# Memory product by heads, moved to the front of the next round, and a new order of the scores

### What is the reference?

```python
# attention with a memory, for every head
scores = q @ k.T / 8, causally masked;  a = softmax(scores)
local   = a @ v
q_p     = phi(q)                                  # phi(x) = x + 1 for x > 0, else exp(x)
mem_out = (q_p @ M_prev) / (q_p @ z_prev + 1e-6)  # the memory product, 64 + 1 columns
g       = sigmoid(beta)
x       = g * mem_out + (1 - g) * local           # 1152 x 512
# a dense layer: h = x @ w_in, clipped square, @ w_out
# a mixture of 8 experts, one expert a token, capacity 288
```

### What does the change do?

Every memory product is made one head at a time, in 64 rows of the array and 65 columns, with each head's results in a PSUM bank of its own; the zeros in mz are gone, and so is their memset. The product of a pair whose round is neither the first nor the last moves from the end of its round to the next round, behind the first two turned groups and in front of the scores. The scores of rounds three to eight go in the order 3, 1, 2, 0 in place of 3, 2, 0, 1. VectorE does turn_q ahead of scale_memory in place of behind it, and ScalarE does copy_x ahead of its two first copies of turned probabilities. The products of the first and the last pair stay where they were, at the end of their rounds, but also go by heads.

```diff
--- before.py
+++ after.py
@@ -433,8 +433,7 @@
         NPT = 7
         NPA = 3
         NPV = NPT - NPA
-        MSTEP = 171
-        assert 2 * MSTEP + 2 * MW <= 512 <= 3 * MSTEP and (NT - 1) * MSTEP + 2 * MW <= 1024
+        assert NT * MW <= 512
 
         def pt_index(j, g):
 
@@ -452,10 +451,9 @@
 
             return probT[:, :, q0:q0 + NFULL * KSTEP].rearrange("p h (c w) -> p h c w", w=KSTEP)[:, :, 0:c, 0:n]
 
-        def mem_bank(i):
-
-            return bank_b[:, 0:NT * MSTEP].rearrange("p (t w) -> p t w", w=MSTEP)[:, :, 0:2 * MW].rearrange(
-                "p t (h w) -> p t h w", w=MW)
+        def mem_bank():
+
+            return bank_b[:, :].rearrange("p (h c) -> p h c", h=2)[:, :, 0:NT * MW].rearrange("p h (t w) -> p t h w", w=MW)
 
         def chunks(eng, body):
 
@@ -1010,11 +1008,11 @@
                 if r == 1:
                     exp_s(0, 4)
                     guard_sums(0, 1)
+                if r > 1:
+                    copy_x(r - 2)
                 if r > 0:
                     copy_pt(r - 1, 0)
                     copy_pt(r - 1, 1)
-                if r > 1:
-                    copy_x(r - 2)
                 if r == NPAIR - 2:
                     x_hi_part(0)
                 if r < NPAIR:
@@ -1212,8 +1210,6 @@
             for h in range(2):
                 for g in range(2):
                     dve.memset(of_head[D * h:D * h + D, g:g + 1], float(g == h)).then_inc(s_zero, 1)
-            for h in range(2):
-                dve.memset(mz[D * h:D * h + D, :, 1 - h, :], 0.0).then_inc(s_pads, 1)
             for n in range(2):
                 dve.memset(qpT[n][:, S:NT * P], 0.0).then_inc(s_pads, 1)
 
@@ -1266,7 +1262,7 @@
 
             def row_max(i, u, heads=(0, 1)):
 
-                dve.wait_ge(s_s, 4 * i + (2, 3, 2, 1, 4)[u])
+                dve.wait_ge(s_s, 4 * i + ((2, 3, 2, 1, 4) if i < 2 else (3, 2, 3, 1, 4))[u])
                 for h in heads:
                     c = COLS[u][h]
                     if i > 0:
@@ -1298,13 +1294,13 @@
             def scale_memory(i):
 
                 dve.wait_ge(s_nm, i + 1)
-                dve.scalar_tensor_tensor(out=nrm[:, :, :], in0=mem_bank(i)[:, :, :, D], scalar=1e-6,
+                dve.scalar_tensor_tensor(out=nrm[:, :, :], in0=mem_bank()[:, :, :, D], scalar=1e-6,
                                          in1=gate_inv[:, 2 * i:2 * i + 2].unsqueeze(1).to_broadcast([P, NT, 2]),
                                          op0=ALU.add, op1=ALU.mult).then_inc(s_nr, 1)
                 dve.wait_ge(s_nr, 2 * i + 1)
                 dve.reciprocal(nrm[:, :, :], nrm[:, :, :]).then_inc(s_nr, 1)
                 dve.wait_ge(s_nr, 2 * i + 2)
-                dve.tensor_tensor(mem[i % 2][:, :, :, :], mem_bank(i)[:, :, :, 0:D],
+                dve.tensor_tensor(mem[i % 2][:, :, :, :], mem_bank()[:, :, :, 0:D],
                                   nrm[:, :, :].unsqueeze(3).to_broadcast([P, NT, 2, D]), ALU.mult).then_inc(s_mn, 1)
 
             def phi(n):
@@ -1348,10 +1344,10 @@
                 j = r - 1
                 if r == 1:
                     row_factor(0, 1)
+                if 1 < r < NPAIR - 1:
+                    turn_q(r + 1)
                 if r > 1:
                     scale_memory(r - 1)
-                if 1 < r < NPAIR - 1:
-                    turn_q(r + 1)
                 if r < NPAIR:
                     row_max(r, 3)
                     if r == 1:
@@ -1902,10 +1898,13 @@
                 if i == 0:
                     pe.wait_ge(s_m, 32)
                     pe.wait_ge(s_zc, 2)
-                    pe.wait_ge(s_pads, 7)
+                    pe.wait_ge(s_pads, 5)
                 pe.wait_ge(s_mx, NMX * i + 8)
                 for t in range(NT):
-                    last = pe.matmul(mem_bank(i)[:, t, :, :], qpT[i % 2][:, t * P:(t + 1) * P], mz[:, i, :, :], start=True, stop=True)
+                    for h in range(2):
+                        part = slice(D * h, D * h + D)
+                        last = pe.matmul(mem_bank()[:, t, h, :], qpT[i % 2][part, t * P:(t + 1) * P], mz[part, i, h, :],
+                                         start=True, stop=True)
                 last.then_inc(s_nm, 1)
 
             def add_memory(j):
@@ -2130,7 +2129,13 @@
                 if r > 0:
                     turn_prob(j, 0)
                     turn_prob(j, 1)
-                if r < NPAIR:
+                if 1 < r < NPAIR:
+                    memory(j)
+                    scores(r, 3)
+                    scores(r, 1)
+                    scores(r, 2)
+                    scores(r, 0)
+                elif r < NPAIR:
                     scores(r, 3)
                     scores(r, 2)
                     scores(r, 0)
@@ -2167,7 +2172,7 @@
                 if r == 0:
                     turn_k()
                     turn_tails(1)
-                if r < NPAIR:
+                if r in (0, NPAIR - 1):
                     memory(r)
 
             def chunk(c, first):
```

### What did one profiled run look like?

The page is one execution under the profiler, slowest core; times in us unless marked ns, Lnnn a source line. Parts: engine busy times, 40 slices in busy tenths (PEclk is TensorE's granted clock), DMA queues, the critical chain, the costliest instruction groups (busy, mean ns, idle before and its releaser), DMA issues.

```text
span 288.1 us, 6562 instructions
## 1 busy us (share of the span) xinstructions
PE 280.6 (97%) x2459; PEld 240.1 (83%) x2459; DVE 203.8 (71%) x547; ACT 155.8 (54%) x346; POOL 134.6 (47%) x155
## 2 busy tenths in 40 slices
PE   7999999999999999999999999999999999999992
PEld 6766776677678988888899998989898989899972
DVE  6889998988967278697886567885687655677040
ACT  1998977978976144645554246244625354760020
POOL 5797999999989100290776002101421133300022
PEclk9999999999999999999999999999999999999999
DMA  9999999964467500000000163952302400876902
GB/s 162 159 222 228 199 181 207 233 126 157 143 185 186 163 0 2 0 2 0 2 0 2 27 97 55 394 199 45 61 9 43 74 11 0 315 270 231 351 36 62
DMA packets 80327, 34.87 MB, mean 121 GB/s; under 512 B 71793, under 2 KB 71801, under 8 KB 79780
## 3 DMA queue, kind: packets, MB, share of 16 engines
q1 hardware_dynamic: 77604, 33.14, 46.1%
q10 hardware_dynamic: 2416, 0.59, 1.2%
q0 software_dynamic: 272, 0.67, 0.7%
HBM read 28.46 MB, written 6.01 MB: 120 GB/s over the span
## 4 chain that ended last, share of the span: by engine, by line
PE 96%; DVE 2%; POOL 1%; issue 1%; POOLq 0%
PE bank_a L1974 18%; PE bank_b L1974 18%; PE bank_out L1930 6%; PE bank_b L2035 5%; PE bank_pt L2035 5%; PE bank_pt L1884 4%; PE bank_b L1908 3%; PE bank_a L1820 3%; PE bank_b L2240 2%; PE bank_a L2240 2%; PE bank_a L2250 2%; PE bank_b L2250 2%; PE bank_out L2007 2%; PE bank_b L1820 2%; PE bank_a L1815 2%; PE bank_out L1927 2%
## 5 line engine op out<-in xcount | busy, mean ns | idle before, releaser
L769 POOL TENSOR_SCALAR prob<-prob,rl,gate_loc 128x512 f32<-128x512 f32 (+3 forms) x64 | 40.7, 652 | 3.7 <-DVE rl L1320 3.2
L1974 PE MATMUL bank_a<-x_hi,win_hi 128*128 128x288 f32 (+2 forms) x128 | 39.2, 306 | 0.0
L1974 PE MATMUL bank_b<-x_hi,win_hi 128*128 128x288 f32 (+2 forms) x128 | 38.4, 300 | 0.0
L1061 ACT ACTIVATE g_raw<-bank_a,biases 128x576 f32<-128x576 f32 (+2 forms) x16 | 11.9, 742 | 48.5 <-DVE sq L1409 48.5
L1974 PE MATMUL bank_b<-x_hi,win_lo 128*128 128x288 f32 (+2 forms) x128 | 37.8, 295 | 0.0
L1974 PE MATMUL bank_a<-x_hi,win_lo 128*128 128x288 f32 (+2 forms) x128 | 37.8, 295 | 0.0
L1974 PE MATMUL bank_b<-x_lo,win_hi 128*128 128x288 f32 (+2 forms) x128 | 37.7, 295 | 0.0
L1974 PE MATMUL bank_a<-x_lo,win_hi 128*128 128x288 f32 (+2 forms) x128 | 37.7, 295 | 0.0
L974 ACT ACTIVATE prob<-prob,negmax 128x512 f32<-128x512 f32 (+3 forms) x64 | 35.2, 552 | 4.4 <-DVE negmax L1278 4.2
L798 POOL TENSOR_TENSOR x_lo<-xT,x_hi 128x1152 fp32r<-128x1152 f32 (+2 forms) x4 | 10.7, 2664 | 49.7 <-ACT x_hi L998 49.7
L1416 DVE TENSOR_TENSOR g_raw<-g_raw,sq 128x576 f32<-128x576 f32 (+2 forms) x32 | 30.6, 958 | 1.0 <-ACT sq L1062 0.8
(11 more groups left out here) (322 smaller groups left out, 763.5 us busy)
## 6 DMA issues: line engine op xcount, KB each, us to landing
w_sb<-in_moe_w_dram SPq DMA_DIRECT2D x6, 2048.0 KB, 11.3
win_raw<-in_moe_w_in_dram SPq DMA_DIRECT2D x4, 1024.0 KB, 6.0
wout<-in_moe_w_out_dram SPq DMA_DIRECT2D x4, 1024.0 KB, 5.9
out_dram<-zero_row SPq DMA_DIRECT2D x8, 288.0 KB
x_d<-x_rows SPq DMA_DIRECT2D x32, 72.0 KB, 2.0
v_sb<-in_v_dram SPq DMA_DIRECT2D x16, 128.0 KB, 2.7
qn<-in_q_dram SPq DMA_DIRECT2D x24, 72.0 KB, 5.5
kn<-in_k_dram SPq DMA_DIRECT2D x24, 72.0 KB, 3.3
```

The source lines that it names most:

```text
L769: pool.tensor_scalar(prob[u][:, h, :], prob[u][:, h, :], rl[:, c:c + 1], gate_loc[:, 2 * j + h:2 * j + h + 1], ALU.mult, ALU.mult).then_in ...
L1061: act.activation(g_raw[:, 2 * d:2 * d + 2, 0:w], h_bank(d, w), ACT.Relu, bias=biases[:, 1:2]).then_inc(s_re, 1)
L1974: last = pe.matmul(h_bank(d, WIDTHS[c])[:, t, :], w[:, m, f:f + P], x_part(x, c)[:, m, :], start=(m == 0 and n == 0), stop=(m == KT - 1 an ...
```

### What were the times without the change?

| what | value |
|---|---|
| median of 3 runs | 289.1 us (288.94 to 289.25) |
| the profiled execution | 289.8 us, span 288.1 us, mean granted clock 0.999 |
| busy share of the span | PE 97%, PEld 83%, DVE 71%, ACT 54%, POOL 47% |
| chain that ended last | PE 96%, DVE 2%, POOL 1%, issue 1% |
| L1908 (memory product) on that chain | 3% of the span |

### What was predicted before the run?

The prediction took TensorE to bound attention: 0.3 us saved in each of six rounds gives 1.8 us, so 289.1 - 1.8 = 287.3 us, between 285.7 and 289.5, with a chance of 0.70 for faster.

### Did it help?

The kernel now needs 0.52% more time.

The kernel after the change took 290.69 us (median of 6 runs, 290.13 to 290.84), against 288.93 us before: a ratio of 1.0052, 95% interval 1.004 to 1.0064. It is slower by 1.76 us. The profiled execution took 290.84 us, its span 289.1 us, the granted clock was 1.0.

The account below looks back on a forecast made before the run.

Parts of the forecast that it names:

- the halves save 0.3 us a round: Attention rounds, TensorE: the memory product by heads saves 0.3 us a round, an estimate between 0.1 and 0.5 us.
- the slower of the two cases: Memory product: twenty weight loads of 128 columns go one after another, about 1.1 us, saving 0.1 us a round.
- the faster one: Memory product: two heads run side by side like the last values' pairs, about 0.7 us, saving 0.5 us a round.
- The step on the cover: Scores: blocks 3 and 1 cover block 2's 1.33 us for the scaled product, leaving at most 0.1 us of wait.
- VectorE's idle time: VectorE ahead of scaling: transpose in front fills its 0.49 us idle time, allowing a gain up to 0.49 us a round.
- a slower end: Six rounds: halves bring nothing, block 2 waits some 0.25 us longer for VectorE behind its transpose; about 290.6 us, chance 0.15.
- TensorE sets the pace of the rounds: Attention: TensorE sets the pace, with rounds of 11.07 us and groups following one another almost without a gap.
- what a round loses reaches the end: Behind attention TensorE stays busy, so nearly all of the six rounds' 1.8 us change reaches the kernel's end.

### Why was the prediction wrong?

**The main cause.** In each of six rounds block 2 of the scores waits for the scaled memory product. Two parts of the change make that wait together: the product now comes right ahead of the scores, and its halves, which are hardly faster, put a pause of TensorE ahead of the product. Blocks 1, 2 and 0 take 1.70 us in place of 1.40, the round 11.32 in place of 11.07, and six rounds lose 1.43 us in the profiles, where the kernel lost 1.76. That TensorE stands still there is shown: 0.22 us of further products over 64 rows ahead of block 2 left the round at 11.32 us. That it takes both parts is shown as well: with the product alone put back to the end of the round the wait was gone and the round fell to 11.16 us (289.65 us in all), and with the halves alone undone the three blocks took 1.54 us and the round 11.16 us too (289.38 us in all). The halves alone cost 0.09 us a round, the new place with its new orders 0.09, and both together 0.25.

**The step that failed first: the halves save 0.3 us a round.** They save 0.05: 1.17 us for 1.22, close to the slower of the two cases between which the forecast took its 0.3. The forecast took the last values for its model of the faster one, twenty records in 0.68 us; but those load 64 columns of weights a record and the product loads 128. The two heads do run side by side, yet a pair of records takes 1.17 / 10 = 0.12 us, as long as one record over all rows, and the weight loads run for 1.19 us in either form, ten over 128 rows or twenty over 64. With 120 columns in place of 65 the product took 1.22 us, so the time doesn't go by the columns multiplied; that it is the weight loads of 128 columns, which both forms share, fits this but wasn't isolated. The Trainium skill, "TensorE: Matmul & The Clock Gate", section "LDWEIGHTS (loading the stationary operand)", says that a load's time goes by its columns and not by its rows: by that halving the rows gains nothing, with two loads side by side, as long as the columns multiplied fit under the load, and the trace agrees, with 1.19 us of loads for either form.

**The step that was not in the sum: the change of rows.** The forecast put nothing for the border between products over 128 rows and over 64 rows. It costs about 0.1 to 0.17 us, an estimate from three places. Ahead of the halves eight turned tiles take 1.02 us, and 0.93 ahead of a product over all rows: 0.09 at the end of one group. Behind a group over 128 rows block 3 takes 0.97 us, and 0.91 behind the halves: 0.06 at the start of the next. Where a group of turned tiles was moved in between two blocks of the scores, two such borders more cost 0.35 us. With the halves alone, at the old place, there is one border more that shows a cost, behind the product: the round took 11.16 us for 11.07 and the kernel 289.51 us. At the new place the number of borders is the old one, but the one that used to lie ahead of the scores lies ahead of the product, in the chain that block 2 waits for. With the product over all rows at the new place VectorE began to scale 0.15 us sooner after the turned tiles. The Trainium skill, "TensorEngine Tiling (Array Packing)", section "Key Properties", says that changing the tiling mode drains TensorE; the traces agree, with the 0.1 to 0.17 us above.

**The step on the cover: a wait of no more than 0.1 us.** It came to 0.3 us. The forecast had 1.33 us from VectorE's first operation to block 2's first load, which held (62.33 - 61.00), against blocks 3 and 1 as cover, 0.91 + 0.43 = 1.34 us. It left out that VectorE starts only 61.00 - 60.79 = 0.21 us behind the start of block 3, so that 1.54 us have to be covered; the rows before had that gap, 59.03 - 58.83 = 0.20 us behind the start of the turned tiles. So 0.20 us stay open, and blocks 2 and 0, whose first load and product have nothing running ahead of them, take another 0.1 (1.07 us, and 0.96 where nothing waits).

**VectorE's idle time.** The forecast had the transpose in front fill the 0.49 us that VectorE idles for the product. It idled 0.71 us all the same, behind the transpose, because the product came later than the transpose ended. VectorE had room, and TensorE gave it nothing sooner.

**The way to the other side.** The forecast named a slower end, at a chance of 0.15, with 0.25 us a round and 290.6 us in all; 0.25 us and 290.69 us were measured. Its mechanism was half right, so that the nearness is partly luck: the halves bring nothing and block 2 waits, but not because VectorE comes late behind its transpose; it is there 0.71 us ahead of the product.

**What held.** TensorE sets the pace of the rounds, and what a round loses reaches the end: in the profiles the dense layer starts 1.73 us later and TensorE's last group 1.79 us later, and the medians of the kernels differ by 1.76 us.

**What stays open.** Of the 1.73 us, 0.10 lie in the last round and 0.20 ahead of round three. What the first two rounds add differs from trace to trace: the last values of round two start between 22.33 and 23.64 us, latest in the changed kernel. There GpSimd waited 1.77 us for weights from memory, and TensorE was held up once by 0.90 us. With the added work, whose first two rounds are the same, GpSimd waited 0.47 us, with the third turned group moved not at all, and TensorE was not held up; these kernels took 289.74 to 290.30 and 289.84 us, less than 290.69, with the same rounds of 11.32 us. With the product alone put back GpSimd waited 2.30 us and round three took 12.66 us, 11.36 before, so the 289.65 us of that kernel may hold some of it too. So up to about 0.9 us of the 1.76 may come from the first rounds and not from the wait. How much it is in the mean wasn't tried.

### What carries over to other kernels?

Before the rows of a product on TensorE are halved, find whether a record's time moves with the columns multiplied, and take no model with narrower weights. Here 65 or 120 columns took nearly the same time against weights of 128, and the halves gained 0.05 us; whether halves pay with more columns wasn't tried. Count the borders between full rows and half rows in the order of products, and see on which side of a dependent chain each one falls. When a product moves nearer to what needs its result, add up the whole chain from its last record to the waiting load. Work meant to cover it should use the same rows as its neighbours: here 0.22 us of such work was free, and a group over other rows gained nothing.

### What did the runs show of the hardware?

- Two products over 64 rows each ran side by side, and with 65 or 120 columns a pair took 0.117 to 0.122 us, as one over 128 rows with 130 columns took 0.12 us. The weight loads took 1.19 us in all either way.
- A change between 128 and 64 rows cost about 0.1 to 0.17 us, in part at the end of one group (0.09) and in part in the first products of the next (0.06). Across it the first weight load of a group started with its first product (59.62 us both); without it the load started 0.10 us sooner. A turned group of 0.49 us between two blocks of 64 rows took as much from TensorE in pauses as the wait it covered: the round stayed at 11.32 us.
- Three kernels with different orders had the same round of 11.16 us: one costly border more at the old place, by either order of the scores, or a short wait at the new place.
